# Attention and experts in one kernel: another order of SP's DMA issues and of GpSimd's work, reciprocals read back one pair later, mask moves on their own semaphores

## The diff under test

The masks' moves (and the two copies that stand in for them in the first head) count on semaphores `masks_in` of their own, so `prepare_qk`, which waits for `ops_in`, no longer waits for them; the writer of `bits` waits for `masks_in` and TensorE for both. On SP `spread_reciprocals` is divided: the store to DRAM stays at the end of a pair's entries, and the read back comes in the next pair's, between the Q and the K moves of the even head. The V load goes ahead of the even head's masks, and the loads of the next Q and K from the start of the pair's entries to behind these masks; the one store of the probabilities goes to behind `move_even`. On GpSimd `finish_x` comes after `prepare_v(2i+1)` and the weight piece, and `prepare_v(2i+2)` ahead of `prepare_qk(i+2)`. No computation is added or removed.

```diff
--- before.py
+++ after.py
@@ -197,7 +197,7 @@
         def turned(m):
             return bank[:, TR0 + m % 3, 0:HQ]
 
-        MOVES = 16 * 8
+        MOVES, MASKS = 16 * 6, 16 * 2
 
 
         q_in = sem("q_in")
@@ -222,6 +222,7 @@
         v_rounded = sem("v_rounded")
         v_prepared = sem("v_prepared")
         ops_in = [sem(f"ops_in{s}") for s in range(2)]
+        masks_in = [sem(f"masks_in{s}") for s in range(2)]
         slot_full = sem("slot_full")
         slot_taken = sem("slot_taken")
         exp_done = sem("exp_done")
@@ -325,8 +326,8 @@
             def move_masks(i, s):
 
                 sp.wait_ge(slot_taken, place["bits", i] + 1)
-                move(q_lomask[s][mask_rows(s), :], bits[bit_rows_of(0, s), :], s)
-                move(k_himask[s][mask_rows(s), :], bits[bit_rows_of(1, s), :], s)
+                for dst, side in ((q_lomask, 0), (k_himask, 1)):
+                    sp.dma_start(f32(dst[s][mask_rows(s), :]), f32(bits[bit_rows_of(side, s), :])).then_inc(masks_in[s], 16)
 
             def operands_free(n):
 
@@ -353,10 +354,13 @@
                 sp.dma_start(pv_cross[D:P, :], pv_odd[0:D, :]).then_inc(pv_moved, 16)
                 sp.dma_start(pv_even[i % 2][D:P, :], pv_odd[D:P, :]).then_inc(pv_moved, 16)
 
-            def spread_reciprocals(i):
+            def store_reciprocals(i):
 
                 sp.wait_ge(rec_turned_done, i + 1)
                 sp.dma_start(rec_rows.rearrange("c (b r) -> b c r", r=32), rec_turned[:]).then_inc(rec_out, 16)
+
+            def spread_reciprocals(i):
+
                 sp.wait_ge(rec_out, 16 * (i + 1))
                 if i >= 1:
                     sp.wait_ge(x_scaled, i)
@@ -388,35 +392,39 @@
             load_piece(1, 1)
 
             for i in range(PAIRS):
-                if i + 2 < PAIRS:
-                    next_raw(i + 2)
-                if i + 1 < PAIRS:
+                more = i + 1 < PAIRS
+                if more:
                     operands_free(2 * i + 2)
                     sp.wait_ge(q_prepared, i + 2)
+                    sp.wait_ge(k_prepared, i + 2)
                     move_q(0)
-                    sp.wait_ge(k_prepared, i + 2)
+                if i >= 1:
+                    spread_reciprocals(i - 1)
+                if more:
                     move_k(0)
                 if i >= 1:
                     move_odd(i - 1)
-                if i + 1 < PAIRS:
+                if more:
+                    sp.wait_ge(v_prepared, 2 * i + 2)
+                    load_v(i + 1)
                     move_masks(i + 1, 0)
+                if i + 2 < PAIRS:
+                    next_raw(i + 2)
+                if 1 <= i <= 4:
+                    piece_load(i + 1, (i + 1) % 2)
+                if more:
+                    operands_free(2 * i + 3)
+                    move_q(1)
+                    move_k(1)
+                    move_masks(i + 1, 1)
+                move_even(i)
                 if i == 1:
                     sp.wait_ge(p_turned_done, 1)
                     for part in range(2):
                         sp.dma_start(p_rows[32 * part:32 * part + 32, :].rearrange("c (b r) -> b c r", r=32),
                                      p_turned[:, part, :]).then_inc(p_out, 16)
-                if i + 1 < PAIRS:
-                    sp.wait_ge(v_prepared, 2 * i + 2)
-                    load_v(i + 1)
-                if 1 <= i <= 4:
-                    piece_load(i + 1, (i + 1) % 2)
-                if i + 1 < PAIRS:
-                    operands_free(2 * i + 3)
-                    move_q(1)
-                    move_k(1)
-                    move_masks(i + 1, 1)
-                move_even(i)
-                spread_reciprocals(i)
+                store_reciprocals(i)
+            spread_reciprocals(PAIRS - 1)
             move_odd(PAIRS - 1)
             for piece in (FB - 2, FB - 1):
                 piece_load(piece, piece % 2)
@@ -543,15 +551,15 @@
             prepare_v(0)
             prepare_qk(1)
             for i in range(PAIRS):
-                if i >= 1:
-                    finish_x(i - 1)
                 prepare_v(2 * i + 1)
                 if i < FB // 2:
                     first_piece(i)
+                if i >= 1:
+                    finish_x(i - 1)
+                if i + 1 < PAIRS:
+                    prepare_v(2 * i + 2)
                 if i + 2 < PAIRS:
                     prepare_qk(i + 2)
-                if i + 1 < PAIRS:
-                    prepare_v(2 * i + 2)
 
 
             gp.wait_ge(slot_full, len(ring))
@@ -697,7 +705,7 @@
             act.dma_start(f32(q_lomask[0][0:D, :]), f32(q_lo[0:D, :])).then_inc(ops_in[0], 16)
             act.wait_ge(masks_zeroed, 4)
             act.wait_ge(slot_taken, place["bits", 0] + 1)
-            act.activation(q_lomask[0][mask_rows(0), :], bits[bit_rows_of(0, 0), :], ACT.Copy).then_inc(ops_in[0], 16)
+            act.activation(q_lomask[0][mask_rows(0), :], bits[bit_rows_of(0, 0), :], ACT.Copy).then_inc(masks_in[0], 16)
             for u, j in ((0, 0), (0, 1), (0, 2), (1, 0)):
                 exp_tile(u, j)
             for u in range(STEPS):
@@ -802,7 +810,7 @@
                 dve.wait_ge(slot_full, r + 1)
                 for s in range(2):
                     if i >= 1:
-                        dve.wait_ge(ops_in[s], MOVES * i)
+                        dve.wait_ge(masks_in[s], MASKS * i)
                 dve.tensor_scalar(halves(bits[:]), slot(r), bit_low[:, 0:1], bit_size[:, 0:1], ALU.is_gt,
                                   ALU.mult).then_inc(slot_taken, 1)
 
@@ -853,7 +861,7 @@
             bucket_bits(0)
             dve.wait_ge(slot_taken, 1)
             dve.wait_ge(masks_zeroed, 4)
-            dve.tensor_copy(k_himask[0][mask_rows(0), :], bits[bit_rows_of(1, 0), :]).then_inc(ops_in[0], 16)
+            dve.tensor_copy(k_himask[0][mask_rows(0), :], bits[bit_rows_of(1, 0), :]).then_inc(masks_in[0], 16)
             dve.wait_ge(rec_set, 2)
             for u, j in ((0, 0), (0, 1), (0, 2), (1, 0), (1, 1)):
                 clamp(u, j)
@@ -979,6 +987,7 @@
                 s, h = n % 2, u % 2
                 if h == 0 and j == 0:
                     pe.wait_ge(ops_in[s], MOVES * (n // 2 + 1))
+                    pe.wait_ge(masks_in[s], MASKS * (n // 2 + 1))
                 if r >= 2:
                     pe.wait_ge(slot_taken, r - 1)
                 qc = slice((QT * h + j) * P, (QT * h + j + 1) * P)
```

## What the kernel has to compute

```python
# q, k, v: (2, 8, 768, 64); proj: (64, 6)
q_bucket = sum(((q @ proj) > 0) * powers); k_bucket = sum(((k @ proj) > 0) * powers)
scores = where(q_bucket[..., :, None] == k_bucket[..., None, :], q @ k.T / sqrt(64), -1e9)
attn = exp(scores - max(scores)); attn = attn / (sum(attn) + 1e-9)
x = (attn @ v).transpose(0, 2, 1, 3).reshape(1536, 512)
p = probs / (sum(probs) + 1e-9)                      # (1536, 4)
y = sum(p[:, e:e+1] * (relu(x @ w1[e]) @ w2[e]) for e in range(4))   # w1: 512x1024, w2: 1024x512
h = y @ w_in; solu = h * softmax(h)
out = layernorm(solu) * g_ln @ w_out
```

## The kernel as it stood

| what | before |
|---|---|
| median time (lowest to highest of 3) | 963.29 us (963.23 to 963.94) |
| the profiled execution: its time, its span | 965.03 us, 962.9 us |
| busy share of the span: PE, DVE, ACT, POOL | 94%, 39%, 29%, 38% |
| mean granted TensorE clock | 0.977 |
| products with V (L1010) on TensorE, first to last | 25.2 to 292.6 us |
| one `prepare_qk` on GpSimd (162.65 to 168.75) | 6.1 us |
| one `finish_x` on GpSimd (180.19 to 186.82) | 6.6 us |
| one `prepare_v` on GpSimd (168.72 to 170.30) | 1.6 us |

### Profiler output for the unedited kernel

How to read it: one execution, slowest core, us unless ns; L and a number is a source line. 1 busy time by engine, 2 the same in 40 slices (tenths; PEclk the granted TensorE clock), 3 DMA queues, 4 the chain that set the end, 5 groups by cost and what they waited for, 6 DMA issues and landing times.

```text
span 962.9 us, 12930 instructions
## 1 busy us (share of the span) xinstructions
PE 903.1 (94%) x4416; PEld 777.0 (81%) x4416; DVE 378.2 (39%) x731; ACT 282.2 (29%) x585; POOL 370.2 (38%) x371
## 2 busy tenths in 40 slices
PE   5896977878899999999999999999999999999998
PEld 4886876878898888888888888888888888788886
DVE  4884756667682122121212122121212121665553
ACT  3784756557682010110110010111010010222222
POOL 4445436335447221670205741036702088611100
PEclk9998989889999999999999999999999999999999
DMA  8645554573434100230000310002200012000001
GB/s 230 163 121 159 145 132 116 144 175 95 114 76 176 77 0 0 65 109 0 0 0 22 105 47 0 0 0 87 87 0 0 0 40 91 1 22 22 22 22 44
DMA packets 25640, 65.21 MB, mean 68 GB/s; under 512 B 5536, under 2 KB 7712, under 8 KB 25480
## 3 DMA queue, kind: packets, MB, share of 16 engines
q1 hardware_dynamic: 25224, 63.84, 23.2%
q10 hardware_dynamic: 384, 0.98, 0.4%
HBM read 36.80 MB, written 3.31 MB: 42 GB/s over the span
## 4 chain that ended last, share of the span: by engine, by line
PE 74%; POOL 10%; issue 9%; DMA 3%; DVE 2%; SPq 1%; ACT 1%; POOLq 0%; DVEq 0%; ACTq 0%
PE bank L1052 9%; PE bank L1054 9%; PE bank L1067 9%; PE bank L1066 9%; PE bank L1065 9%; PE bank L1053 9%; PE bank L1113 2%; PE bank L1115 2%; PE bank L1114 2%; PE bank L1010 2%; PE bank L987 2%; DMA k_himask<-bits 2%; PE bank L1085 2%; PE bank L1087 2%; PE bank L1086 2%
## 5 line engine op out<-in xcount | busy, mean ns | idle before, releaser
L885 DVE SCALAR_TENSOR_TENSOR g_lo<-bank,g_hi 128x512 fp32r<-128x512 f32 x96 | 66.4, 692 | 344.3 <-ACT g_hi L725 344.3
L725 ACT ACTIVATE g_hi<-bank 128x512 fp32r<-128x512 f32 x96 | 57.4, 598 | 456.9 <-PE bank L1054 456.9
L573 POOL TENSOR_TENSOR y_acc<-y_acc,y_part 128x512 f32<-128x512 f32 x48 | 60.9, 1304 | 273.1 <-DVE y_part L891 273.1
L815 DVE TENSOR_SCALAR_CACHE_REDUCE masked<-bank 128x768 f32<-128x768 f32 x96 | 91.7, 956 | 66.3 <-PE bank L987 60.5
L1010 PE MATMUL bank<-pt_hi,v_hilo 128*128 128x384 f32 x192 | 75.5, 393 | 38.7 <-POOL v_hilo L501 38.7
L677 ACT ACTIVATE pt_hi<-bank 128x384 fp32r<-128x384 f32 x192 | 84.4, 490 | 90.7 <-PE bank L998 90.2
L822 DVE TENSOR_TENSOR pt_lo<-bank,pt_hi 128x384 fp32r<-128x384 f32 x192 | 97.5, 549 | 2.6 <-ACT pt_hi L677 2.5
L668 ACT ACTIVATE prob<-masked,row_min 128x768 f32<-128x768 f32 x96 | 90.2, 939 | 4.2 <-DVE masked L815 3.6
L998 PE MATMUL bank<-ident,prob 128*128 128x128 f32 x576 | 80.9, 276 | 2.1 <-DVE pt_lo L822 1.9
L998 PEld LDWEIGHTS bank<-ident,prob 128*128 128x128 f32 x576 | 69.9, 142 | 6.9 <-DVE pt_lo L822 2.9
L1052 PE MATMUL bank<-x_hi,wa_hi 128*128 x192 | 74.8, 390 | 0.0
(11 more groups left out here) (137 smaller groups left out, 1701.8 us busy)
## 6 DMA issues: line engine op xcount, KB each, us to landing
w_raw<-weights_in SPq DMA_DIRECT2D x40, 512.0 KB, 3.3
q_hihi<-q_hi SPq DMA_DIRECT2D x30, 192.0 KB
k_raw<-k_t SPq DMA_DIRECT2D x8, 384.0 KB, 5.2
v_raw<-v_in SPq DMA_DIRECT2D x8, 384.0 KB, 4.2
k_himask<-k_hi SPq DMA_DIRECT2D x16, 192.0 KB
k_hilo<-k_hi SPq DMA_DIRECT2D x16, 192.0 KB
k_hilo<-k_lo SPq DMA_DIRECT2D x16, 192.0 KB
rec_wide<-rec_rows SPq DMA_DIRECT2D x16, 192.0 KB, 3.3
```

The costliest lines, as they stand in the source:

```text
L815: dve.tensor_scalar(halves(masked[k % 3][:]), slot(r), CLAMP, None, ALU.min, ALU.min, accum_out=row_min[:, k % 3:k % 3 + 1]).then_inc(slot ...
```

## A guess before measuring

TensorE's waits in attention were taken as the bound: 38.7 us of waits and about 15 of low clock, at most 54 us, less 10 left in place, gave 963.3 - 44 = 919 us, between 908 and 938 (8 chances in 10).

## Measured

The edit saved 4.6% of the run time.

| what | after |
|---|---|
| median time (lowest to highest of 4) | 920.21 us (914.88 to 921.28) |
| kernel before, on the same chip (median of 4) | 963.37 us |
| ratio to before, 95% interval | 0.954 (0.950 to 0.958) |
| the profiled execution: its time, its span | 921.09 us, 919.0 us |
| busy share of the span: PE, DVE, ACT, POOL | 97%, 41%, 31%, 40% |

The stretch of the V products fell from 267.4 to 223.5 us, by 43.9 us, and the span fell by the same 43.9 us (962.9 to 919.0). So the whole gain lies in attention.

A forecast was written before the change was run, and what follows sets the result against it.

The forecast's parts named there:

- The main cause: In attention, TensorE waits for GpSimd's `v_hilo`, 38.7 us in eleven waits; both `prepare_v` go ahead of the work delaying them.
- two kinds of wait: TensorE's waits for `v_hilo`: one follows `prepare_qk` (5.04 us at 170.36), the other `finish_x`, which waits for the odd moves.
- The clock: On TensorE each wait costs twice, as the granted clock falls behind it (0.72 over 9.9 us); about 15 us in all.
- The ceiling: Eight undisturbed attention pairs of some 26.7 us take 213 us, against 267.4 us for the V products; at most 54 us go.
- SP's part: On SP, the wait for the reciprocals' store is taken out; counted as gain, with no size of its own.
- Freeing `prepare_qk` from the masks: On GpSimd, `prepare_qk` no longer waits for the mask moves; counted as gain, with no size of its own.
- The loops that were to remain: SP's loop of issues and moves and GpSimd's loop of `prepare_qk`, odd moves, `finish_x` and V remain, each near 27 us.
- the landing: In SP's loop, the time until the last moves have arrived, put at 3 to 4 us.
- 1.5 us a pair over the floor: In attention a pair takes 28.2 us, 1.5 over the undisturbed pair, which leaves 10 us of the 54 in place.
- The way to be slower: V's load stands behind the spread and moves; 1 us more in each of seven pairs gives 970 us; slower 0.03.

## Afterwards

### Why the prediction of 919 us held, and which of its steps did not

**The main cause, right.** The forecast was that attention loses its time in TensorE's waits for the split V, and that moving GpSimd's split of V (`prepare_v`) ahead of the finishing of the last output (`finish_x`) and of the split of Q and K (`prepare_qk`) ends them. The waits were 38.7 us in eleven before and none after, the stretch of the V products fell by 43.9 us, and the span by 43.9. GpSimd's order alone, in the kernel before, gave 913.1 us against 964.4; with that order put back the changed kernel took 985.0. GpSimd's order is the main cause of the gain, and more than all of it: alone it gives 51 us, the whole change 43.

**Why one swap moved so much.** Half of that order, `prepare_v(2i+1)` ahead of `finish_x`, gave 921.8 us in the kernel before, though the waits behind `finish_x` were the shorter kind (0.7 to 3.6 us, against 3.5 to 6.3 behind `prepare_qk`). The forecast spoke of two kinds of wait; it was one loop. SP waits for that V before it loads the next one, its next moves stand behind, `prepare_qk` waits for these, and TensorE waits for the V behind `prepare_qk`. With the swap `prepare_qk` started every 28.9 to 31.1 us instead of every 36.5 to 39.3, and the longer kind of wait fell from 26.3 us in five to 9.6 us in six. The other half of the order, which was not run alone, adds the rest (913.1 us with both). The Trainium skill, in DMA: Bandwidth & Descriptors, section Anatomy of one DMA — SWDGE (gpsimd) path, says that the DMA engines do not wait on semaphores and that any such wait takes place on the issuing sequencer before the DMA is handed out. The traces agree: before, SP stood 40.4 us in four waits ahead of the V load between 83 and 250 us, and every move behind it stood too.

```profile
SPq L301 <- POOL v_hilo L501: 40.4, 4, 11.3
```

**The clock, right.** A wait was to cost twice. In the 9.9 us behind a wait of 5.04 us the granted clock was 0.72 before; after the change, the mean over the span was 0.994 instead of 0.977. All waits of TensorE in the first 330 us fell from 54.7 to 22.4 us, by 32.3; the other 12 us or so of the 43.9 are an estimate of what the low clock had cost (the forecast had some 15 us of it in all). The Trainium skill, in TensorE: Matmul & The Clock Gate, section What's actually happening, says that "the default state is throttled, and activity releases the throttle", between 1.2 and 2.4 GHz; the trace agrees, with a stretch of 3.3 us at 0.50, the lower level, behind that same wait:

```profile
172.00:175.30 3.30, 3.30 (x12) 3.30 (x11) 0.96 (x2) 0.00 (x0) 0.00 (x0) 0.50 1.04 271
```

**The ceiling, right within 2 us.** Eight undisturbed pairs were reckoned at 213 us, 54 less than before. With the reciprocals read back right behind their store, as before, and the rest of the change in place, the V products span 211.5 us and the kernel takes 909.5. A whole pair with its bit sums takes 27.3 us rather than 26.7 (82.64 less 55.32). That the stretch is no longer than forecast is partly due to its ends: the first scores lie ahead of the first product with V, and the last pair has no bit sums.

**SP's part, wrong in sign.** The forecast counted it as gain that SP no longer waits for the reciprocals' store. It is a loss. With the read back (the spread) right behind the store again the changed kernel took 909.5 us instead of 920.2 (ratios 0.943 and 0.954 to the kernel before), so the deferral costs 10.7 us. SP had time at that place: it waited for GpSimd's `q_lo` anyway. Where the change puts the spread, SP has none: its two issues (1.42 us) stand between `q_lo` and the moves that the next `prepare_qk` needs, and its transfers meet these moves. The last operand move of a head, `k_hilo<-k_lo`, landed 5.0 us after its issue (median, 60 to 240 us) in the changed kernel, the first row, and 4.0 with the early spread, the second:

```profile
k_hilo<-k_lo SPq DMA_DIRECT2D x11, 192.0 KB, 5.0
```

```profile
k_hilo<-k_lo SPq DMA_DIRECT2D x11, 192.0 KB, 4.0
```

How the 10.7 us divide between issue time and slower landings was not separated. Freeing `prepare_qk` from the masks, also counted as gain, is worth 2.4 us by the medians (922.6 with the masks counted on the shared semaphore again), and the intervals overlap, so it is not shown to gain anything. Everything on SP but the deferral, these semaphores included, gains 3.6 us together (913.1 us with GpSimd's order alone, 909.5 with all but the deferral).

**The loops that were to remain, right in kind, short by some 3 us.** Two loops, SP's and GpSimd's, were put near 27 us. One turn in the changed kernel took 29.9 us (`q_lo` done at 109.68 and at 139.59): 17.6 us of issues hardly with a gap (109.74 to 127.29), 6.1 us until the last move had landed (133.38), 6.2 us of `prepare_qk`.

```profile
107.83 1.85 POOL L525 TENSOR_TENSOR q_lo<-q_raw,q_hi 128x768 fp32r<-128x768 f32 x1
109.74 0.51 SPq L312 DMA_DIRECT2D q_lomask<-q_lo  x1
...
126.21 1.08 SPq L312 DMA_DIRECT2D k_hilo<-k_lo  x1
...
133.38 0.84 POOL L517 TENSOR_SCALAR k_hi<-k_raw 128x768 fp32r<-128x768 f32 x1 [4.31 <-DMA k_hilo<-k_lo]
...
137.74 1.85 POOL L525 TENSOR_TENSOR q_lo<-q_raw,q_hi 128x768 fp32r<-128x768 f32 x1
```

The 22 issues took 0.80 us each, near the forecast's 0.87. By the forecast's own terms 22 issues, `prepare_qk` and the landing make 28.2 to 29.2 us, not near 27; the term that was too small besides is the landing, taken as 3 to 4 us. GpSimd had no slower loop of its own: in the same turn it stood 5.8 us for the odd moves and 4.3 us for `k_lo`'s. As TensorE needs only 27.3 us a pair, the slack ran out at the fourth pair, and four waits of 0.9 to 3.7 us followed, 7.8 us in all. The forecast took 1.5 us a pair over the floor and called it 10 us, which is right for seven pairs (10.5); over all eight it is 12. The V products spanned 223.5 us, 12 more than with the early spread.

**Where luck came in.** The 919 us are so near because two errors cancelled. The loops alone leave next to nothing: without the deferral TensorE waited 2.0 us in all from 25 to 330 us. The deferral, counted as gain, cost about what the forecast had set aside for the loops.

**The way to be slower.** V's load behind the spread and the moves did not make V late; no wait for `v_hilo` was left. But the danger was real in another form: SP's new order puts the even head's masks and the raw loads behind the V load, and with GpSimd's old order, where SP waits long for that V, the kernel takes 985.0 us, a loop of 40.0 us a pair.

### What to carry to other kernels

Where two in-order queues feed each other, follow one turn of the loop through both traces (who starts, who waits, what stands behind it) before pricing single waits: a swap that ends a short wait can end the long one. Put work whose result is needed late behind work whose result is needed soon, and place a DMA's issue where its queue waits anyway; deferring it to save a wait costs time if it then stands on the loop. A change of several reorderings deserves a run of each part: here one part alone (913 us) beat the whole (920 us), and the whole without one other part was faster still (910 us).

### What was unexpected of the hardware

A move of 192 KB within SBUF, issued as last of a string, took 6.1 us from the end of its issue to the start of what waited for it (127.29 to 133.38), while SP's issues of single moves in that string took between 0.5 and 1.5 us each. In the stretch from 147.70 to 154.08, in the next turn, the DMA engines were busy 0.94 of the time at 241 GB/s.
